# Moving exponentials, casts and norm steps between their neighbours, and three TensorE waits ahead of a projection

## What was changed

The exponentials of the four blocks are issued after the rounding of that step instead of before it, and ScalarE rounds h in those steps too, where VectorE did. In tile 2 the two halves of the next tile's scaling are done behind the roundings of steps 7 and 8, where both were in step 7, around the rounding. In step 8 of tile 1 VectorE's share of the scaling comes after that step's mix steps instead of before. TensorE's waits for the transposes are made before the projection instead of behind its first quarter; the transposes stay where they are.

```diff
@@ -456,8 +456,8 @@
 
             def tile(T, t, first=False, last=False):
                 xf = turn_after(T)
-                squares_at, scales_at = ((0, 1), (2, 3)) if T > 3 else ((), {3: (4, 5)}.get(T, ()))
-                squares_early, scales_early = {0: 10, 1: 7, 2: 6, 3: 3}.get(T), {0: 11, 1: 8, 2: 7}.get(T)
+                squares_at, scales_at = ((0, 1), (2, 3)) if T > 3 else ((), {2: (7, 8), 3: (4, 5)}.get(T, ()))
+                squares_early, scales_early = {0: 10, 1: 7, 2: 6, 3: 3}.get(T), {0: 11, 1: 8}.get(T)
                 for f in range(FB):
                     b = pair(t, step_of(f, xf))
                     if f == 2 and not first:
@@ -477,24 +477,21 @@
                         scale(T + 1, 1 - t, range(J // 2))
                     if f == xf and not (first or last):
                         x_high(T + 1, 1 - t, pair(t, xf + 1))
-                    if (T, f) in exps_at:
-                        rest_exps(*exps_at[T, f])
-                    else:
-                        act.wait_ge(h_done, FB * T + f + 1)
-                        if not (first and f < HB):
-
-                            act.wait_ge(bank_left, 2 * J * (FB // 2 * T + (f - 2) // 2))
-                        nc.scalar.activation(h_hi[:, f % HB, :], h[:, f % 2, :], ACT.Copy).then_inc(h_hi_done, 1)
+                    act.wait_ge(h_done, FB * T + f + 1)
+                    if not (first and f < HB):
+
+                        act.wait_ge(bank_left, 2 * J * (FB // 2 * T + (f - 2) // 2))
+                    nc.scalar.activation(h_hi[:, f % HB, :], h[:, f % 2, :], ACT.Copy).then_inc(h_hi_done, 1)
                     if last:
                         continue
-                    if T == 2 and f == scales_early:
-                        scale(T + 1, 1 - t, range(J // 2, J))
                     if f in squares_at:
                         n, share = squares_at.index(f), J // len(squares_at)
                         square(T + 1, 1 - t, range(n * share, (n + 1) * share))
                     if f in scales_at:
                         n, share = scales_at.index(f), J // len(scales_at)
                         scale(T + 1, 1 - t, range(n * share, (n + 1) * share))
+                    if (T, f) in exps_at:
+                        rest_exps(*exps_at[T, f])
                 if first:
                     x_high_moved(1, 1, pair(0, xf + 1))
 
@@ -692,21 +689,16 @@
                         if f == 7:
                             wo_low(1)
                         second_conv(sum(seconds[:f]), sum(seconds[:f + 1]))
-                    if T == 1 and f == 8:
-                        scale_rest(2, 0)
                     if mixes:
                         for c, n in steps_of(T, f):
                             mix_waits(c, n)
                             mix(c, c % 2, n)
                     if first and f == xf:
                         scale_rest(1, 1)
+                    if T == 1 and f == 8:
+                        scale_rest(2, 0)
                     if f == xf and not (first or last):
                         x_low(T + 1, 1 - t, pair(t, xf + 1))
-                    if (T, f) in exps_at:
-
-                        dve.wait_ge(h_done, FB * T + f + 1)
-                        dve.wait_ge(bank_left, 2 * J * (FB // 2 * T + (f - 2) // 2))
-                        nc.vector.tensor_copy(h_hi[:, f % HB, :], h[:, f % 2, :]).then_inc(h_hi_done, 1)
                     dve.wait_ge(h_hi_done, FB * T + f + 1)
                     nc.vector.tensor_tensor(h_lo[:, f % HB, :], h[:, f % 2, :], h_hi[:, f % HB, :].bitcast(F32),
                                             ALU.subtract).then_inc(h_lo_done, 1)
@@ -856,9 +848,6 @@
                 for k in range(J):
                     project_two(T, f, k)
                     if k == 0 and turned is not None:
-                        pe.wait_ge(silu_done, FB * T + turn_after(T))
-                        pe.wait_ge(h_done, FB * T + turn_after(T))
-                        pe.wait_ge(xn_done, 2 * J * (T + 2))
                         turn_x(T + 1, 1 - turned, pair(turned, f + 4))
 
             def tile(T, t, first=False, last=False):
@@ -881,6 +870,11 @@
                             pe.wait_ge(wo_lo_done, 1)
                     if first and f == 8:
                         pe.wait_ge(wo_lo_done, 2)
+                    if f + 1 == xf and not (first or last):
+
+                        pe.wait_ge(silu_done, FB * T + xf)
+                        pe.wait_ge(h_done, FB * T + xf)
+                        pe.wait_ge(xn_done, 2 * J * (T + 2))
                     project(T, f - 2, t if f + 1 == xf and not (first or last) else None)
                 if first:
```

## The program it belongs to

```python
# 4 x 4096 tokens, D = 192, F = 1536, 8 heads, 7 taps
w = weight_gen - np.max(weight_gen, axis=-1, keepdims=True)
w = np.exp(w)
w = w / (np.sum(w, axis=-1, keepdims=True) + 1e-09)
x_pad = np.concatenate([zeros((B, 6, D)), x], axis=1)
x_unf = x_pad[:, idx, :].reshape(B, S, K, H, group)      # 7 shifted copies
x = np.einsum('bshk,bskhg->bshg', w, x_unf).reshape(B * S, D)
...
rms = np.sqrt(np.mean(x * x, axis=-1, keepdims=True) + 1e-06)
xn = x / rms * rms_g
g = xn @ w_gate
silu = g * (1.0 / (1.0 + np.exp(-g)))
val = xn @ w_val
return (silu * val @ w_out)
```

## Baseline

| what | before |
|---|---|
| time, median of 3 runs | 1275.33 us (1274.92 to 1276.86) |
| profiled execution, its time / span | 1275.33 / 1273.4 us |
| TensorE (PE) busy | 1259.5 us, 99% |
| VectorE (DVE) busy | 1004.1 us, 79% |
| ScalarE (ACT) busy | 660.9 us, 52% |
| DVE h (L686), x384 | 264.5 us, 689 ns each |
| ACT h_hi (L487), x380 | 239.9 us, 631 ns each |
| ACT silu (L469), x384 | 228.7 us, 595 ns each |
| ACT xn (L409), x240 | 69.5 us, 360 ns each |
| one tile in the steady state | 38.6 us, PE busy 38.60, DVE 31.46, ACT 19.89 |

### Its profile

One profiled execution on the slowest core, in us unless ns is written; L12 is line 12 of the kernel. 1 busy time (PEld: TensorE's weight loads), 2 busy tenths in 40 slices (PEclk: granted clock), 3 DMA queues, 4 the chain that ended last, 5 costly groups with the idle time before them and its releaser, 6 DMA issues.

```text
span 1273.4 us, 32479 instructions
## 1 busy us (share of the span) xinstructions
PE 1259.5 (99%) x13544; PEld 1244.2 (98%) x13544; DVE 1004.1 (79%) x1520; ACT 660.9 (52%) x1422; POOL 44.7 (4%) x75
## 2 busy tenths in 40 slices
PE   8999999999999999999999999999999999999998
PEld 6889999999999999999999999999999999999998
DVE  6989988888788888788787787877777877877643
ACT  4555555565446555445564455554455554455543
POOL 1000000000000000000000000000000000000000
PEclk8999999999999999999999999999999999999999
DMA  9101321221211212212212212212112112121010
GB/s 288 45 19 52 109 61 38 69 66 48 69 48 48 69 50 64 57 41 67 70 45 70 57 39 69 69 45 70 55 41 70 52 62 57 42 66 39 14 39 14
DMA packets 19734, 76.29 MB, mean 60 GB/s; under 512 B 3212, under 2 KB 4876, under 8 KB 19464
## 3 DMA queue, kind: packets, MB, share of 16 engines
q1 hardware_dynamic: 18764, 72.78, 19.0%
q10 hardware_dynamic: 828, 1.47, 0.5%
HBM read 38.06 MB, written 12.58 MB: 40 GB/s over the span
## 4 chain that ended last, share of the span: by engine, by line
PE 93%; DVE 3%; DMA 1%; ACT 1%; issue 1%; ACTq 0%; POOL 0%; DVEq 0%
PE up_ps L804 60%; PE out_ps L844 23%; PE out_ps L848 10%; DMA raw<-in_moe_w_val 1%; DVE h L686 1%; PE up_ps L753 1%; DVE prod L224 1%; DVE y L226 1%; DVE h_lo L711 0%; ACT xn L409 0%; DMA taps<-in_weight_gen 0%; ACTq L372 0%; ACT xn L401 0%; POOL inv_rms L336 0%; ACT silu L469 0%
## 5 line engine op out<-in xcount | busy, mean ns | idle before, releaser
L804 PE MATMUL up_ps<-xT,w_hi 64*128 64x512 f32 x4608 | 815.9, 390 | 1.6 <-DVE h L686 0.8
L804 PEld LDWEIGHTS up_ps<-xT,w_hi 64*128 64x128 f32 x4608 | 535.9, 184 | 8.7 <-issue 3.0
L804 PE MATMUL up_ps<-xT,w_lo 64*128 64x512 f32 x2304 | 507.5, 387 | 0.0
L844 PE MATMUL out_ps<-wo,h_hi 64*128 64x384 f32 x3072 | 461.6, 354 | 2.0 <-DVE h_lo L711 1.1
L848 PE MATMUL out_ps<-wo,h_lo 64*128 64x192 f32 x3072 | 437.4, 247 | 0.0
L686 DVE TENSOR_TENSOR h<-up_ps,silu 128x512 f32<-128x512 f32 x384 | 264.5, 689 | 187.2 <-ACT silu L469 185.1
L487 ACT ACTIVATE h_hi<-h 128x512 fp32r<-128x512 f32 x380 | 239.9, 631 | 329.4 <-DVE h L686 329.3
L848 PEld LDWEIGHTS out_ps<-wo,h_lo 64*128 64x128 f32 x3072 | 368.5, 187 | 0.4
L844 PEld LDWEIGHTS out_ps<-wo,h_hi 64*128 64x128 f32 x3072 | 363.8, 184 | 3.4 <-DVE last L638 1.5
L469 ACT ACTIVATE silu<-up_ps 128x512 f32<-128x512 f32 x384 | 228.7, 595 | 243.1 <-PE up_ps L804 236.9
L711 DVE TENSOR_TENSOR h_lo<-h,h_hi 128x512 fp32r<-128x512 f32 x384 | 263.3, 686 | 35.2 <-ACT h_hi L487 34.8
(11 more groups left out here) (76 smaller groups left out, 305.8 us busy)
## 6 DMA issues: line engine op xcount, KB each, us to landing
x_buf<-in_x SPq DMA_DIRECT2D x30, 960.0 KB, 4.7
xT<-xT SPq DMA_DIRECT2D x90, 256.0 KB, 3.8
result<-last SPq DMA_DIRECT2D x32, 384.0 KB, 2.3
taps<-in_weight_gen SPq DMA_DIRECT2D x1, 3136.0 KB, 20.8
raw<-in_moe_w_gate SPq DMA_DIRECT2D x3, 384.0 KB, 9.5
raw<-in_moe_w_val ACTq DMA_DIRECT2D x3, 384.0 KB, 11.2
last<-in_moe_w_out SPq DMA_DIRECT2D x1, 1152.0 KB, 18.8
x_first<-in_x SPq DMA_DIRECT2D x2, 384.0 KB, 7.7
```

Source lines behind the costliest of these rows:

```text
L804: mm = nc.tensor.matmul(ps[:, banks, :], w[rows, s, cols], xT[rows, t, s, part, :], start=(at == 0), stop=ends)
L844: nc.tensor.matmul(out_ps[:, j, 0:2 * D], h_hi[rows, g % HB, cols], wo[rows, g, :, :].rearrange("p a d -> p (a d)"), start=(g == 0 and k < ...
```

## Timing with the edit

New time over old: 1.0060, so slower.

The kernel after took 1282.67 us (median of 5 runs, 1282.13 to 1285.17) against 1275.33 us before. The ratio is 1.0060, interval 1.0050 to 1.0072: the change made the kernel slower by 0.6%. The two medians are 7.3 us apart, the ratio makes it 7.7 us.

A forecast was written before the change was run, and what follows sets the result against it. TensorE, busy 99% of the span, was taken to bound the kernel, so the change could only add stalls: 1.5 + 0.7 + 1.2 + 2.0 + 1.2 + 0.5 = 7.1 us, giving 1282.5 us, between 1279.0 and 1285.5.

The forecast's parts named there:

- Tile 15: Exponentials wait for h and rounding, so SiLU of step 10 and h of step 11 move later; tile 16 stalls 2.0 us.
- Tiles 9 and 5: The shorter blocks of exponentials in these tiles cost about 1.2 and 0.5 us.
- Tile 2, exponentials of step 1: Exponentials in tile 2 delay the summing of the previous tile's output, 0.7 us.
- Tile 1: Four norm steps come ahead of VectorE's scaling and the wait stands ahead of the projection: about 1.5 us.
- Tile 2, scaling behind the rounding of step 8: Second half of the scaling follows the rounding that starts when the projection wants to start: at least 1.2 us.
- The 28 later tiles: h of step 4 ends 0.5 us before the earlier wait asks for it, so these tiles pay nothing.
- The upper end of the range: 1285.5 us, if VectorE stays late through tile 2.
- The way to no slowdown: VectorE's and ScalarE's slack absorbs the exponentials, tile 1 and 2 stalls shrink to 1 us each: 1277.3 us; same 0.09.
- The rival for the main cause: Follow-up forecast: ScalarE's four roundings, not the exponentials' order, cost most of the 5.3 us, about 1280 us; no chance given.

## Review

### Why the prediction was right

The kernel took 1282.67 us where 1282.5 was forecast. The agreement to 0.2 us is luck: the forecast sum was 7.1 us, TensorE's start times give 7.94 us, the medians differ by 7.3 us, and the runs of the kernel after lie from 1282.13 to 1285.17 us. Five of the six terms were 0.1 to 0.3 us too small and one 0.2 too large. The mechanism held. TensorE is the bound (99% busy before), the change takes no work from it, and everything it does is to make TensorE wait at a few places, where the time is not recovered: behind each of them its start times, taken against those of before, stay level to 0.12 us. The main cause is the place of the exponentials: with them alone moved behind the rounding the kernel before took 1281.16 us against 1274.89, ratio 1.0046, and TensorE lost 5.28 us of the 7.94 us that all parts cost.

Point by point:

- Tile 15, forecast 2.0 us, measured 2.23. The forecast was that the next SiLU would go from 645.09 to about 647.5, as the exponentials first wait for h and its rounding, and that h of step 11 would follow from 649.5 to 651.9. In the profile after, less the 4.05 us by which TensorE was late already, SiLU starts at 647.48 and h ends at 651.86. So h was late by 1.97 us, as forecast. What was undersized is the cost of a stall: from the end of h at 655.91 to TensorE's matmul at 656.06 there are 0.15 us, which the forecast had not, and from there to the next pair of steps it took 4.41 us, where it took 4.30 before.
- Tiles 9 and 5, forecast 1.2 and 0.5 us, measured 1.49 and 0.72, too small by 0.2 to 0.3 us again. These and tile 15 also show how the cost follows the length of a block: the exponentials last 0.95, 1.70 and 2.45 us and cost 0.72, 1.49 and 2.23. Between these three blocks each further 0.75 us of exponentials cost TensorE 0.74 to 0.77 us: ScalarE's slack was used up.
- Tile 2, exponentials of step 1, forecast 0.7 us, measured 0.88: they hold up the copy of the previous output on ScalarE (from 113.42 to 115.85 us), its sum on VectorE (from 115.83 to 116.68), and so the projection that writes the same output buffer.
- Tile 1, forecast 1.5 us, measured 1.62. VectorE's four norm steps, 1.4 us, stand ahead of the scaling that TensorE needs next, and the wait, now made ahead of the projection, leaves no quarter of it to cover them. With the waits put back behind that quarter the stall was 0.93 us.
- Tile 2, scaling behind the rounding of step 8, forecast 1.2 us, measured 1.00: near it, but by errors that cancel. The forecast took the old start of the rounding, 136.01 us, and added the scaling of 1.2 us, but not the rounding's own 0.63. On the other side nothing but half of the scaling is done in step 7 now, so the SiLU of step 8 and the rounding came earlier against TensorE's work. Less the 0.91 us that TensorE was late already, the SiLU started at 134.19 us, where it had started at 134.68, and the rounding at 135.55, 0.46 us before its old 136.01. By the same measure the projection began 1.41 us later (138.36 less 0.91, against 136.04). Some 0.4 us of that came back, since TensorE in the kernel before had waited for h behind this projection, until 139.19, and after doesn't. With the waits put back behind the first quarter the loss was 0.33 us.
- The 28 later tiles were forecast to pay nothing for the earlier waits, since h of step 4 is ready 0.5 us before. In tile 16 of the kernel after it ends at 670.43, and the projection starts at 670.96 without idle time. TensorE's start times show no stall there, in the kernel after or in the one with the waits put back.
- The upper end of the range was for a VectorE that stays late through tile 2. It didn't: the stalls of tile 2 are 0.88 and 1.00 us with the exponentials moved, and 0.99 us at the transposes without them.
- The way to no slowdown, slack that absorbs the exponentials, fell: ScalarE is busy 52% of the span, but in tile 15 the block and its two table loads fill it for 5.05 us without a gap (640.02 to 645.07 before).

The rival for the main cause was the engine: ScalarE rounds h in four more steps, at 0.63 us where VectorE took 0.42. With the roundings moved and the exponentials still first the kernel before took 1275.16 against 1274.89 us, ratio 0.9998 (0.9988 to 1.0008). And with the exponentials first again in the kernel after and the four roundings back on VectorE, it took 1277.78 us, 2.61 us lost by TensorE in tiles 1 and 2. The parts, 5.28 and 2.61 us, add up to the whole within 0.05 us.

The rounding doesn't reload a table. The Trainium skill, ScalarE: Activation LUTs, section "Table sets: the hidden batching unit", says that cheap functions such as copy are in every set; the trace agrees: in the kernel with the four roundings moved alone, the exponentials of tile 15 end at 643.13 us, the rounding runs from 643.03 to 643.64, and only then, at 643.66, comes the table load for the SiLU. The same page, section "What ACT_TABLE_LOAD costs", gives about 1283 ns for the load and about 2.66 us for a switch with its drain. The load is 1.28 us here, but the switch is no longer than that: exponentials ended at 650.22, load from 650.24, SiLU from 651.53 us. The measurement decides: a switch costs 1.3 us here.

### What to carry to other kernels

A long instruction block on an engine that is half idle still has to start where that engine would otherwise wait, and not behind that wait: here exponentials that ran while VectorE formed h left TensorE without a wait behind them in tiles 6, 10 and 16 (with all four roundings moved to ScalarE behind them it lost 0.35 us), and the same exponentials behind h's rounding cost up to 2.2 us a block. To price such a move, follow the next instruction of the engine to the bounding engine's next wait, and subtract the slack that the row of before shows there. A wait that is moved earlier costs only where what it waits for is late, and there it costs the work that it used to let through (0.69 and 0.67 us here, for a quarter of a projection of 0.54 us). To find where microseconds went in a kernel whose bounding engine is 99% busy in both profiles, subtract the start times of that engine's repeated pieces and look where the difference steps; its idle times alone showed 3.0 us at the starts of three tiles, where 4.44 us were lost.

### What the runs showed that was not expected

A stall costs TensorE more than the lateness of its operand: between the end of h and the next matmul 0.15 us pass (655.91 to 656.06), and the pair of steps that follows takes 0.11 us longer. And a wait for several semaphores named the SiLU as its releaser, though that had ended 0.9 us before TensorE went on; the scaling ended 0.2 us before. With the waits at another place the same stall was put down to VectorE's scaling.
